# Gate logits taken in the matmuls that turn x into rows, with a changed opening and expert chunks in pairs

### What is the reference?

```python
def attention(q, k, v):                       # q, k, v: (8, 8, 576, 64)
    scores = q @ k.transpose(0, 1, 3, 2) / 8
    gamma = 1 - 2.0 ** (-5 - arange(8))       # one decay for each head, causal
    scores *= where(rel >= 0, gamma ** rel, 0)
    return scores @ v                         # x: (4608, 512) after the heads are joined

def routed(x, modality_id, w_gate, modality_bias, w1, w2):
    logits = x @ w_gate + modality_bias[modality_id]       # w_gate: (512, 8)
    e_idx = argmax(logits)                    # one of 8 experts for each token
    gate = softmax(logits)[e_idx]
    return gate * (relu(x @ w1[e_idx]) @ w2[e_idx])        # w1: (8, 512, 1024)

def last(x, w_in, w_out):                     # w_in: (512, 2048)
    h = relu(x @ w_in)
    return (h * h) @ w_out
```

### Which lines change?

The gate's weights (8 columns for each block of 128 features) are put beside an identity in `with_gate`. A block of `xt_a` is multiplied by this 136 columns wide operand with an ordinary matmul, which gives the rows and the block's share of the logits at once; two blocks share the 8 columns of logits in one bank (`L_HOME`), and VectorE adds the two halves and the bias. The four gate matmuls, ScalarE's copy of their parts and the matmul that summed them are gone, and so is the late order of the last tiles. VectorE adds the first half and picks the expert of t-1 within tile t. Only the outputs of odd heads wait for `x_ready` and for the first half. The ranks are 64 columns wide. Weight pieces of the first expert are spread over two tiles in three. GpSimd's setup, the opening order on ScalarE and VectorE, and five filler matmuls at TensorE's start are changed. In the expert stage, chunks of the next tile's `up` and of this tile's `down_e` alternate two by two.

```diff
-        wg_sb = at("wg_sb", 50, [P, KD, P])
+        with_gate = at("with_gate", 49, [P, KD // 2, 2, P + EXPERTS])
...
+        X_HOME = [(ps_xt, 0), (ps_xt, P + EXPERTS), (ps_route, P), (ps_route, 2 * P + EXPERTS)]
+        L_HOME = [ps_xt[:, P:P + EXPERTS], ps_route[:, 2 * P:2 * P + EXPERTS]]
...
             return t + 1 + sum(is_seam(i) for i in range(t + 1))
+
+        def piece_at(t):
+
+            i = (t - PAIR) // 3 * 2 + (t - PAIR) % 3
+            return i if t >= PAIR and (t - PAIR) % 3 < 2 and i < 2 * KF else None
 
         def states(t):
 
...
@@ -563,21 +562,19 @@
 
         @block.gpsimd
         def _(pool):
-            pool.memset(wg_sb[:], 0.0).then_inc(s_pool0, 1)
             pool.memset(ident[:], 0.0).then_inc(s_pool0, 1)
             pool.memset(ones[:], 1.0).then_inc(s_pool0, 1)
-            pool.wait_ge(s_pool0, 3)
+            pool.wait_ge(s_pool0, 2)
             pool.affine_select(out=ident[:], in_=ident[:], compare_op=ALU.not_equal, fill=1.0, base=0,
                                pattern=[[-1, P]], channel_multiplier=1).then_inc(s_pool0, 1)
 
             pool.affine_select(out=causal[:], in_=ones[:], compare_op=ALU.is_ge, fill=0.0, base=0,
                                pattern=[[1, P]], channel_multiplier=-1).then_inc(s_pool0, 1)
-            pool.memset(pick[:], 0.0).then_inc(s_pool0, 1)
-            pool.wait_ge(s_pool0, 6)
-            for m in range(KD):
-                pool.affine_select(out=pick[:], in_=pick[:], compare_op=ALU.not_equal, fill=1.0, base=-CG * m,
-                                   pattern=[[-1, EXPERTS]], channel_multiplier=1).then_inc(s_pool0, 1)
-                pool.wait_ge(s_pool0, 7 + m)
+            pool.wait_ge(s_pool0, 4)
+
+            for b, at0 in enumerate((0, EXPERTS)):
+                pool.tensor_copy(with_gate[:, :, b, at0:at0 + P], ident[:].unsqueeze(1).broadcast_to([P, KD // 2, P]))\
+                    .then_inc(s_pool0, 1)
             pool.iota(iota_i[:], [[1, SLOTS]], base=0, channel_multiplier=0).then_inc(s_pool0, 1)
             pool.iota(token_i[:], [[P, TILES]], base=0, channel_multiplier=1).then_inc(s_pool0, 1)
...
 
             for t in range(TILES):
                 scale_k(t)
-                if t >= 5:
-                    scatter(t - 5)
-                if t == TILES - 1:
+                if t >= 4:
                     scatter(t - 4)
                 if 0 < t <= EXPERTS + 1:
                     pool.memset(pad_rows[:, t - 1, 0:DIM], 0.0).then_inc(pads_zeroed, 1)
...
-                act.activation(x_row[r][:, 0:DIM], ps_xt[:], ACT.Copy).then_inc(x_ready, 1)
-
-            def logit_parts(t):
-                act.wait_ge(parts_done, t + 1)
-                if t > 0:
-                    act.wait_ge(logits_done, t)
-                act.activation(parts_sb[:], ps_route[:, 3 * P:4 * P], ACT.Copy).then_inc(parts_ready, 1)
+                if t == TILES - 1:
+                    act.wait_ge(route_step, step_count(t, 1))
+                for b in range(2):
+                    rows = x_row[r][:, 0:DIM].rearrange("p (c n d) -> p n c d", c=2, d=HD)[:, 2 * b:2 * b + 2]
+                    ps, at0 = X_HOME[2 * b]
+                    both = ps[:, at0:at0 + 2 * (P + EXPERTS)].rearrange("p (n w) -> p n w", n=2)
+                    ins = act.activation(rows, both[:, :, 0:P].rearrange("p n (c d) -> p n c d", c=2), ACT.Copy)
+                ins.then_inc(x_ready, 1)
 
...
 
-            act.wait_ge(s_pool0, 3)
+            act.wait_ge(s_pool0, 2)
             act.activation(ones16[:], ones[:], ACT.Copy).then_inc(ones16_ready, 1)
             act.wait_ge(decay_loaded, 16)
-            for n in range(SPREADS):
+            for n in range(3):
                 spread_decay(n)
             keys_t(0)
-            act.wait_ge(s_pool0, 1)
+            for n in range(3, SPREADS):
+                spread_decay(n)
             for c in range(2):
-                act.dma_start(wg_sb[c * HD:(c + 1) * HD, :, 0:EXPERTS], w_gate_v[c]).then_inc(gate_loaded, 16)
+                act.dma_start(gate_raw[c * HD:(c + 1) * HD], w_gate_v[c]).then_inc(gate_loaded, 16)
             decay_columns_a(2, ps_o)
             decay_columns_a(3, ps_xt)
             act.wait_ge(zeroed, ZEROED)
+            act.wait_ge(gate_loaded, 32)
+            act.activation(with_gate[:].rearrange("p a b w -> p a (b w)")[:, :, P:P + 2 * EXPERTS],
+                           gate_raw[:].rearrange("p (a b) e -> p a (b e)", b=2), ACT.Copy).then_inc(gate_spread, 1)
             for t in range(TILES):
                 if t > 0:
                     x_rows(t - 1)
                 if t + 1 < TILES:
                     keys_t(t + 1)
-                if t == LATE + 1:
-                    softmax_sum(t - 2)
+                if piece_at(t - 1) is not None:
+                    first_piece_high(piece_at(t - 1))
                 if t > 0:
-                    logit_parts(t - 1)
-                if PAIR < t <= 3 * PAIR and (t - 1) % PAIR < KF:
-                    first_piece_high((t - 1) % PAIR + ((t - 1) // PAIR - 1) * KF)
-                if 2 <= t <= LATE:
-                    softmax_sum(t - 2)
+                    softmax_sum(t - 1)
                 x_columns(t)
                 if t % PAIR < PAIR - 1:
                     next_state(t)
-                if LATE < t < TILES - 1:
-                    softmax_sum(t - 1)
-            logit_parts(TILES - 1)
-            softmax_sum(TILES - 2)
             x_rows(TILES - 1)
             softmax_sum(TILES - 1)
 
...
             dve.memset(causal_seam[0:EDGE, EDGE:P], 0.0).then_inc(s_dve0, 1)
+            dve.memset(step2[:, 0, EXPERTS - 1:EXPERTS], float(CAPT * (1 - EXPERTS))).then_inc(s_dve0, 1)
+            decay_columns(0, ps_xt)
+            dve.wait_ge(decay_t_ready, 1)
+            queries_t(0)
+
+            dve.wait_ge(s_pool0, POOL_SETUP)
+            dve.tensor_copy(iota_f[:], iota_i[:]).then_inc(s_dve0, 1)
+            dve.wait_ge(s_dve0, 6)
             dve.tensor_scalar(region[:], iota_f[:, 0:EXPERTS], float(CAP), None, ALU.mult).then_inc(s_dve0, 1)
             dve.tensor_scalar(down8[:], iota_f[:, 0:EXPERTS], -1.0, float(EXPERTS), ALU.mult, ALU.add).then_inc(s_dve0, 1)
             dve.tensor_scalar(thr[:], iota_f[:, 0:SURE], float(ET), None, ALU.mult).then_inc(s_dve0, 1)
-            dve.memset(step2[:, 0, EXPERTS - 1:EXPERTS], float(CAPT * (1 - EXPERTS))).then_inc(s_dve0, 1)
             dve.tensor_tensor(up_to[:], iota_f[:, 0:EXPERTS].unsqueeze(2).broadcast_to([P, EXPERTS, EXPERTS]),
                               iota_f[:, 0:EXPERTS].unsqueeze(1).broadcast_to([P, EXPERTS, EXPERTS]), ALU.is_ge)\
                .then_inc(s_dve0, 1)
-            dve.wait_ge(s_dve0, 6)
+            dve.wait_ge(s_dve0, 7)
             dve.tensor_copy(base[:], region[:]).then_inc(s_dve0, 1)
-            decay_columns(0, ps_xt)
-            dve.wait_ge(decay_t_ready, 1)
-            queries_t(0)
             dve.wait_ge(s_setup_dma, 32)
             dve.tensor_copy(mod_rows[:], mod_i[:, :, 0]).then_inc(mod_ready, 1)
...
 
-            def add_bias(t):
-
-                dve.wait_ge(logits_done, t + 1)
+            def add_half(t):
+
                 if t > 1:
                     dve.wait_ge(exp_done, t - 1)
-                dve.tensor_tensor(logits[:, t % 2, :], ps_route[:, 2 * P:2 * P + EXPERTS],
-                                  bias_all[:, t, :], ALU.add).then_inc(route_step, 1)
+                dve.tensor_tensor(logits[:, t % 2, :], L_HOME[0], bias_all[:, t, :], ALU.add).then_inc(half_added, 1)
+
+            def add_bias(t):
+
+                dve.wait_ge(half_added, t + 1)
+                dve.tensor_tensor(logits[:, t % 2, :], logits[:, t % 2, :], L_HOME[1], ALU.add).then_inc(route_step, 1)
 
             def choose(t):
 
...
                         dve.wait_ge(decay_t_ready_a, 2)
                         dve.wait_ge(decay_t_ready, 3)
                     queries_t(t + 1)
-                if t == 0:
-                    decay_columns(4, ps_route)
-                if t == LATE + 1:
-                    place_row(t - 3)
-                    gate_row(t - 3)
-                if s >= 0:
-                    own_place(s)
-                    place_row(s)
-                    gate_row(s)
-                if t == 1:
-                    set_bias()
-                if PAIR < t <= 3 * PAIR and (t - 1) % PAIR < KF:
-                    first_piece_low((t - 1) % PAIR + ((t - 1) // PAIR - 1) * KF)
-                if t == LATE:
+                if t > 0:
+
+                    dve.wait_ge(x_ready, t)
+                if t > 0:
+                    add_half(t - 1)
+                if t >= 2:
                     take_ranks(t - 2)
-                if t >= LATE:
+                if t == COUNTED + 1:
+
+                    dve.wait_ge(route_step, step_count(t - 2, 8))
+                    dve.tensor_copy(early[:], base[:]).then_inc(early_known, 1)
+                if t > 0:
                     add_bias(t - 1)
                     choose(t - 1)
```

(186 more changed lines are left out.)

3 lines of the change are left out of this document (removed).

### What did one profiled run look like?

The page is one execution under the profiler, slowest core; times in us unless marked ns, Lnnn a source line. Parts: engine busy times, 40 slices in busy tenths (PEclk is TensorE's granted clock), DMA queues, the critical chain, the costliest instruction groups (busy, mean ns, idle before and its releaser), DMA issues.

```text
span 1435.8 us, 29205 instructions
## 1 busy us (share of the span) xinstructions
PE 1418.5 (99%) x10883; PEld 1274.9 (89%) x10884; DVE 815.9 (57%) x1912; ACT 529.7 (37%) x1118; POOL 125.4 (9%) x141
## 2 busy tenths in 40 slices
PE   8999999999999999999999999999999999999999
PEld 7888879999899999898899999998999999999997
DVE  5888772432332223336885675756657575665754
ACT  4455531221221111224443443434335343343433
POOL 3433321001020101010000000000000000000000
PEclk9999999999999999999999999999999999999999
DMA  8899836211041111114322131221313122131211
GB/s 196 213 258 254 208 116 257 75 45 52 37 176 42 46 44 44 46 46 133 89 73 88 45 111 52 76 84 54 103 52 103 52 72 84 45 118 45 81 53 59
DMA packets 170746, 137.46 MB, mean 96 GB/s; under 512 B 118876, under 2 KB 127232, under 8 KB 170624
## 3 DMA queue, kind: packets, MB, share of 16 engines
q1 hardware_dynamic: 161712, 107.73, 26.6%
q0 software_dynamic: 8032, 27.94, 5.1%
q10 hardware_dynamic: 880, 0.14, 0.1%
HBM read 102.53 MB, written 33.24 MB: 95 GB/s over the span
## 4 chain that ended last, share of the span: by engine, by line
PE 97%; DVE 1%; DMA 1%; issue 1%; ACT 0%; ACTq 0%; POOL 0%; SPq 0%; DVEq 0%; POOLq 0%
PE bank L1505 91%; PE bank L1691 1%; PE bank L1521 1%; PE bank L1529 1%; PE bank L1551 1%; PE bank L1774 1%; DMA x_in<-x_sorted 0%; DMA x_sorted<-x_row,place_i 0%; PE bank L1512 0%; DVE scores_sb L1058 0%; DVE q_t L939 0%; PE bank L1866 0%; DVE first L1012 0%; ACT L717 0%; DVE w_l L1241 0%
## 5 line engine op out<-in xcount | busy, mean ns | idle before, releaser
L1505 PEld LDWEIGHTS bank<-xs,w_up 128*128 128x128 f32 x3048 | 382.8, 191 | 13.5 <-DVE u_sb L1374 1.5
L1505 PE MATMUL bank<-xs,w_up 128*128 128x256 f32 x3048 | 389.3, 283 | 1.4 <-issue 1.1
L1505 PE MATMUL bank<-wout_h,sq_h 128*128 128x512 f32 x576 | 226.4, 393 | 0.0
L1505 PE MATMUL bank<-wout_l,sq_h 128*128 128x512 f32 x576 | 225.7, 392 | 0.0
L1505 PE MATMUL bank<-wout_h,sq_l 128*128 128x512 f32 x576 | 224.3, 389 | 0.0
L1154 DVE SCALAR_TENSOR_TENSOR hidt_l<-bank,hidt_h 128x256 fp32r<-128x256 f32 x152 | 64.0, 424 | 261.4 <-ACT hidt_h L768 261.3
L768 ACT ACTIVATE hidt_h<-bank 128x256 fp32r<-128x256 f32 x152 | 58.1, 383 | 323.6 <-PE bank L1505 323.6
L1505 PE MATMUL bank<-xt_h,w_h 128*128 128x256 f32 x608 | 173.1, 285 | 3.2 <-DVE xt_l L1145 1.7
L1390 DVE TENSOR_TENSOR sq_l<-sq,sq_h 128x512 fp32r<-128x512 f32 x144 | 99.6, 691 | 128.3 <-ACT sq_h L866 127.1
L1505 PE MATMUL bank<-xt_h,w_l 128*128 128x256 f32 x608 | 171.9, 283 | 0.0
L1505 PE MATMUL bank<-xt_l,w_h 128*128 128x256 f32 x608 | 171.9, 283 | 0.0
(11 more groups left out here) (216 smaller groups left out, 1835.2 us busy)
## 6 DMA issues: line engine op xcount, KB each, us to landing
wout_raw<-in_moe_w_out SPq DMA_DIRECT2D x144, 256.0 KB, 2.6
x_in<-x_sorted SPq DMA_DIRECT2D x19, 520.0 KB, 3.7
y_in<-y_rows SPq DMA_DIRECT2D x36, 256.0 KB, 4.1
out<-y_in SPq DMA_DIRECT2D x36, 256.0 KB, 2.3
qkv<-in_k SPq DMA_DIRECT2D x32, 256.0 KB, 4.0
qkv<-in_q SPq DMA_DIRECT2D x32, 256.0 KB, 4.8
qkv<-in_v SPq DMA_DIRECT2D x32, 256.0 KB, 5.0
w_raw<-in_moe_w POOLq DMA_DIRECT2D x4, 2048.0 KB, 12.7
```

The costliest lines, as they stand in the source:

```text
L1505: return nc.tensor.matmul(*args, skip_group_check=True, **kw)
```

### What were the times without the change?

| what | value |
|---|---|
| median of 3 runs | 1437.55 us (1436.69 to 1437.61) |
| the profiled execution, its own time | 1437.49 us |
| its span | 1435.8 us |
| granted TensorE clock, mean | 1.0 |
| TensorE busy | 1418.5 us (99%) |
| VectorE busy | 815.9 us (57%) |
| ScalarE busy | 529.7 us (37%) |
| GpSimd busy | 125.4 us (9%) |
| start of the scores of one tile and of the next (timeline of TensorE) | 121.08 and 126.37 us |
| first 25 us: TensorE busy | 18.47 us |
| 200 to 239 us: TensorE busy | 36.11 of 39.00 us |
| 260 to 320 us (expert stage): TensorE busy | 60.00 of 60.00 us |

### What happened to the run time?

The edit hardly moved the run time (-0.38%).

The changed kernel takes 1431.24 us (median of 6 runs, 1430.29 to 1433.13) against 1437.12 us before (6 runs): 0.9962 of the time, 95% interval 0.9952 to 0.9972, about 5.9 us less. The profiled execution took 1433.13 us with a span of 1431.3 us, the slowest of the six, so its trace shows 4.5 us of the gain.

What follows compares the result with a forecast made beforehand. TensorE was taken to bound the first stage and never idle in the expert stage. The terms -6 + 1.5 - 0.6 - 1 - 1 gave about -7 us, so 1430.5 us, range 1426 to 1438 us.

Steps and rivals of the forecast that it cites:

- The tile of the first stage: First stage, TensorE: cheaper matmuls net -0.16 us a tile, half-width ranks perhaps 0.02 us; -6 us over 34 tiles.
- The gate matmuls and the sum: First-stage tile: removing them saves 0.24 us for the logit sum and 0.35 us for the gate matmuls.
- The x step: First-stage tile: x's four transposes, 0.44 us, become 136-column fp32 matmuls of 0.96 us, 0.52 us more.
- a switch into the gate matmuls: First-stage tile: gate matmuls start 0.09 us later behind k's transposes than like transposes do; added to the saving.
- New waits: First stage: VectorE adds half the logits after x's copy, picks the expert in the same tile; 1.5 us given back.
- the loop that the forecast called dangerous: First stage: x's matmuls through exponential to x's next columns outlasts TensorE's tile; 13.6 us lost, about 1442 us; slower 0.12.
- The opening: Kernel start: filler ahead and a shorter GpSimd setup give -1 us, the least certain term.
- The end of routing: End of routing: one copy and one small matmul fewer in the chain give -0.6 us.
- Expert chunks in pairs: Expert stage: TensorE never idle, so pairing saves only at switches between matmul shapes; -1 us by estimate.

### Why the prediction came out as it did

The change made the kernel 5.9 us faster, and the forecast was 7 us, with the total inside its range. But its largest term was sized about two and a half times too high, and other terms made up for that, so the closeness of the total is in part luck.

*The tile of the first stage, forecast -0.16 us from the matmuls and -0.02 us from the ranks, -6 us over 34 tiles.* This step failed in its size. A plain tile went from 5.30 to 5.23 us, and from the scores of tile 2 to those of tile 32 the gain is 2.19 us. The mechanism was right: TensorE is the bound there, and each matmul is paid from start to start. With the transposes of x alone turned into ordinary matmuls the old kernel took 1454.5 us against 1436.9 us, 0.50 us more for each tile. The sizes were off. The gate matmuls and the sum gave back 0.59 us, as forecast. The x step grew by 0.57 us (0.44 to 1.01 us), not 0.52 us: 1.78 us over 14 records is 0.127 us a record and was rounded down to 0.12, and the widening from 128 to 136 columns, named in the forecast, was not put into the price. And 0.09 us, charged to a switch into the gate matmuls, did not come back: the gap from the transposes of k to what follows is 0.53 us before and after, so it belongs to the step itself. The ranks gave 0.03 to 0.04 us; with narrower ranks alone the old kernel's tile fell from 5.30 to 5.27 us. In sum 0.59 - 0.57 + 0.04 is 0.06 us, against 0.07 us measured. The Trainium skill (Perfetto Trace Analysis, section Transposes) advises a real transpose rather than a standard matmul; the 17.7 us of the run with plain matmuls agree, and the change pays only because the gate's logits ride in the same matmuls.

*New waits, forecast +1.5 us.* They cost almost nothing, and why is the finding of this study: only odd heads wait. The exception is the last tile of each nine, where the outputs begin earlier and the odd heads stall; two such tiles grew from 4.83 to 5.03 us. With even heads waiting too, by two waits taken once in each tile, the kernel took 1439.4 us, slower than before the change (ratio 1.0023), as a plain tile grew to 5.45 us. The half of the logits is added about when the outputs are due; a start that truly waits for it begins 0.25 us after it. Even heads' matmuls cover that time. With those waits repeated at each matmul it was 1445.4 us. So 8 us hang on which heads wait. The path is shorter than the loop that the forecast called dangerous, which went on over the maximum and the exponential to the next columns of x: with even heads waiting, the rows of x had been copied by 121.01 us, VectorE scaled the next q until 121.48 us, the half was added by 121.56 us and the outputs began at 121.81 us. The forecast's longer loop was not seen to bind.

*The opening, forecast -1 us.* It is a larger part than that and in two pieces, about 3 us together. Taking the modality transpose and the bias out of tile 1 removed a wait of 0.79 us, seen in the trace. The fillers are worth more: without them alone the changed kernel took 1433.5 us, 2.25 us more; nine of its eleven executions took 1433.2 us or more, and none of the changed kernel's six did. TensorE begins at half its pace (16 records of scores in 2.08 us, later 1.16 us), and with fillers some executions have the full pace by 5 or 8 us, others only near 12 us. The forecast had named fillers, not that they act by chance. How often they act is open: two of six traces have the early pace, while five of the changed kernel's six executions took at least 1.4 us less than the profiled one, which had the late pace. The two profiles compared show almost nothing of the fillers' gain, which is why they differ by 4.5 us and the medians by 5.9 us.

*The end of routing, forecast -0.6 us.* It gave nothing: the x step of 1.01 us stands in the chain where shorter matmuls and a copy stood, and scores of the last tile to first sorted x take 8.72 us against 8.62 us. Then the granted clock fell to 0.50 for some 3.4 us, after 2.0 us of idle TensorE, and 0.9 us was lost to the second tile of sorted x. With seven fillers in that gap the clock stayed at 1.00 and the stretch took 11.85 us in place of 13.25 us. The fall is no single event: four of the changed kernel's six executions have a mean granted clock of 0.999, all five with those fillers have 1.000, and so have 19 of 19 of the kernel before in one series. But 2.0 us of idle time is not always enough: with even heads waiting too, the same idle time was followed by a granted clock of 1.00. A similar fall was seen in one of three profiles with the old hand-over (the one with narrow ranks), where the idle time is 1.7 us.

*A term the forecast did not have.* The kernel before changed its order from tile 32 on, and its tiles 32 to 34 took 5.75, 5.58 and 5.39 us. The new kernel has one order throughout and 5.23 us each: 1.04 us gained, of which 3 x 0.07 = 0.2 us is what every plain tile gained. In tile 32 of the old kernel a second sum and second ranks push the state product from 182.88 us to 183.33 us. No run isolates this; it is read from the two traces.

*Expert chunks in pairs, forecast -1 us.* Confirmed at -0.7 us: 23.34 us a tile, and 23.38 us again with the chunks one by one.

The main cause is thus TensorE's own time and the order around it, not one removed wait: about 2.2 us from slightly cheaper tiles, 1.0 us from the single order at the end, 0.7 us from the pairs, 0.8 us from the wait in tile 1, and some 2 us in the median from a faster start, less 1 us at the hand-over. These add to 5.7 us of 5.9 us, but the match proves little: the first four and the last are read from traces and the start from medians. The size of the fillers' share is the least certain, as the intervals of the two ratios overlap. The 0.57 us between the two profiles from the last transposes of sorted x to the end was not traced to a cause and is not in the sum; that stretch took 819.9 to 820.3 us in four profiles of the changed kernel and its variants and 820.5 us in the one before, so part of it may be scatter.

### What carries over to other kernels?

Price a matmul of the form and width that it will have, from start to start in a row of neighbours, and take a gap out of the sum only if it can be seen to vanish in another place without that neighbour. When a result is needed late in a step, let only the matmuls that overwrite it wait, and put the independent ones first: here that order was worth 8 us, more than the whole change. Check a sum of small terms by the starts of matching steps in both traces, for a right total can hold terms that are wrong by two and a half times. Do not take a busy share of 100% as proof that an engine never waits.

### What did the runs show of the hardware?

- A float32 transpose of 128 by 128 costs 0.11 us of TensorE (0.44 us for four). Done as an ordinary float32 matmul with the identity it costs 0.235 us (0.94 us for four).
- Busy time of TensorE hides short stalls. With all heads waiting, a tile took 5.51 us on average in place of 5.14 us, and TensorE still counted as busy for 168.47 of 170 us.
- The pace in the opening differs between executions with the same opening: tile 1 began at 13.04, 13.99 or 15.6 us. The page's granted clock shows 1.00 there although the matmuls run at half pace, so the pace is read from their spacing. The Trainium skill (TensorE: Matmul & The Clock Gate, section What's actually happening) has the throttled state as the default, left through activity, with a turning point that varies by half a microsecond from run to run. The spacing of the first matmuls agrees with the default (2.08 us for the scores, later 1.16 us), though no row of granted clock shows it; the turning point varied by far more here, from 5 to 12 us, in an opening in which TensorE also waits for other engines (0.46 and 0.78 us).
- 2.0 us of idle TensorE was followed by some 3.4 us at a granted clock of 0.50 in five of six profiles, and by no fall in the sixth. With filler in the gap the clock stayed at 1.00.
- Wait instructions between queued matmuls were free in plain tiles (5.22 to 5.23 us with two or with eight of them). Where the first matmul had truly stalled, eight more cost about 0.13 us a tile, and six fewer saved 0.12 us (5.03 to 4.91 us).
